# Decays spread over the partitions by a TensorE product instead of a broadcast load, and epsilon's additions placed ahead of the sums of weights

### What is the reference?

```python
def _attn_ref(q, k, v, lam):                 # blocks of 64 positions
    Dmask = np.where(rel >= 0, lam[:, None, None] ** rel[None, :, :], 0.0)
    lam_pow = lam[:, None, None] ** (pos[None, :, None] + 1)
    for b in range(nb):
        intra = np.einsum('bhij,bhjd->bhid', np.einsum('bhic,bhjc->bhij', qb, kb) * Dmask[None], vb)
        inter = np.einsum('bhid,bhde->bhie', qb * lam_pow[None], kv_state)
        out[:, :, sl] = intra + inter
        kv_state = lam_block[None, :, None, None] * kv_state + np.einsum('bhsd,bhse->bhde', kb_dec, vb)

def _moe_ref(x, w_ch1, w_ch2):               # w_ch1 512 x 2048, w_ch2 2048 x 512
    mixed = np.real(np.fft.fft(np.fft.fft(x, axis=1), axis=2))
    u = x + mixed
    mu = np.mean(u, axis=-1, keepdims=True)
    var = np.mean((u - mu) ** 2, axis=-1, keepdims=True)
    un = (u - mu) / np.sqrt(var + 1e-06)
    return u + np.maximum(un @ w_ch1, 0.0) @ w_ch2

def _moe2_ref(x, w_val, conv_w, w_out):
    gate = 1.0 / (1.0 + np.exp(-causal_conv(x, conv_w)))    # 5 taps per channel
    return gate * (x @ w_val) @ w_out
```

### What was edited?

The decays are loaded to one partition (`lam_row`). TensorE multiplies them with a row of ones (one contracted row) into a PSUM bank and VectorE copies the eight columns to `lam_all`. The product stands between the fifth and the last four warm-up products, so the number of TensorE instructions there is the same. The copies to `lam_mine` move from before the scans of the table to behind the first mask. In step 6 the two additions of epsilon for the second batch move ahead of the sums of weights of step 9.

```diff
+        lam_row = sb("lam_row", [1, H])
+        one_row = sb("one_row", [1, P])
...
-            sp.dma_start(lam_all, bass.AP(tensor=lam.tensor, offset=0, ap=[[0, P], [1, H]])).then_inc(s_lam, 16)
+            sp.dma_start(lam_row[:, :], bass.AP(tensor=lam.tensor, offset=0, ap=[[H, 1], [1, H]])).then_inc(s_lam, 16)
...
             pe.wait_ge(s_set, 1)
-            keep_warm(WARM)
+            keep_warm(WARM - 4)
+
+            pe.wait_ge(s_row, 1)
+            pe.wait_ge(s_lam, 16)
+            mm(ps[SPEC][:, 0:H], one_row[:, :], lam_row[:, :], start=True, stop=True).then_inc(s_wide, 1)
+            keep_warm(4)
             scores(0)
...
+            nc.vector.memset(one_row[:, :], 1.0).then_inc(s_row, 1)
             nc.vector.memset(u_pad[0][:, :, 0:PAD], 0.0).then_inc(s_pad, 1)
-            dve.wait_ge(s_lam, 16)
-            for par in range(2):
-                rows = slice(par * Dh, (par + 1) * Dh)
-                nc.vector.tensor_copy(lam_mine[rows], lam_all[rows, par::2]).then_inc(s_mine, 1)
+            dve.wait_ge(s_wide, 1)
+            nc.vector.tensor_copy(lam_all, ps[SPEC][:, 0:H]).then_inc(s_all, 1)
...
             dve.wait_ge(s_eye, 1)
+            dve.wait_ge(s_all, 1)
...
             mask(0)
 
+            for par in range(2):
+                rows = slice(par * Dh, (par + 1) * Dh)
+                nc.vector.tensor_copy(lam_mine[rows], lam_all[rows, par::2]).then_inc(s_mine, 1)
             dve.wait_ge(s_mine, 2)
...
                     tokens_lo()
+                if st.m == 6:
+                    add_eps(2)
+                    add_eps(3)
                 if seven(st.m + 3):
                     combine_weights(st.m + 3)
...
-                if st.m == 6:
-                    add_eps(2)
-                    add_eps(3)
```

More of the change, by code:

```diff
@@ L211, in program @@
         s_lam, s_seq, s_hid, s_cw = (sem(n) for n in ("s_lam", "s_seq", "s_hid", "s_cw"))
+        s_row, s_wide, s_all = (sem(n) for n in ("s_row", "s_wide", "s_all"))
         s_one, s_eye, s_mine, s_tab, s_qpow, s_set = (
```

### Where does the old version spend its time?

One profiled execution on the slowest core, in us unless ns is written; L12 is line 12 of the kernel. 1 busy time (PEld: TensorE's weight loads), 2 busy tenths in 40 slices (PEclk: granted clock), 3 DMA queues, 4 the chain that ended last, 5 costly groups with the idle time before them and its releaser, 6 DMA issues.

```text
span 429.3 us, 6828 instructions
## 1 busy us (share of the span) xinstructions
PE 418.6 (98%) x2626; PEld 353.9 (82%) x2626; DVE 280.7 (65%) x451; ACT 186.9 (44%) x354; POOL 211.1 (49%) x139
## 2 busy tenths in 40 slices
PE   7899999999999999699999999999999999999997
PEld 6788888788888888589898988888788888888886
DVE  5658989759346579938667642526998859669400
ACT  2255842584203457464554442264254342624212
POOL 2543431443886396847797794445645428300000
PEclk9999999999999999989999999999999999999999
DMA  7996701430421121333222333221321221002022
GB/s 223 364 327 225 251 3 33 145 118 9 141 98 40 61 99 49 98 99 96 102 98 68 121 108 100 103 93 52 131 67 47 98 98 50 0 2 98 0 99 98
DMA packets 14863, 44.09 MB, mean 103 GB/s; under 512 B 1904, under 2 KB 2160, under 8 KB 14832
## 3 DMA queue, kind: packets, MB, share of 16 engines
q1 hardware_dynamic: 14832, 43.67, 30.0%
HBM read 40.52 MB, written 3.15 MB: 102 GB/s over the span
## 4 chain that ended last, share of the span: by engine, by line
PE 83%; DVE 11%; DMA 2%; SPq 1%; issue 1%; ACT 1%
PE ps L732 8%; PE ps L733 8%; PE ps L734 8%; PE ps L661 6%; PE ps L669 6%; PE ps L662 6%; PE ps L674 3%; PE ps L676 3%; PE ps L675 3%; PE ps L840 3%; PE ps L839 3%; PE ps L838 3%; PE ps L816 3%; PE ps L817 3%; PE ps L818 3%; PE ps L568 2%
## 5 line engine op out<-in xcount | busy, mean ns | idle before, releaser
L984 ACT ACTIVATE hh<-ps 128x512 fp32r<-128x512 f32 x32 | 18.8, 601 | 88.4 <-PE ps L669 88.4
L1358 DVE SCALAR_TENSOR_TENSOR hl<-ps,hh 128x512 fp32r<-128x512 f32 x32 | 21.6, 687 | 49.1 <-ACT hh L984 49.1
L1442 DVE SCALAR_TENSOR_TENSOR xT<-u_pad,cw,xT 128x768 f32<-128x768 f32 (+2 forms) x48 | 52.6, 1163 | 0.0
L1595 POOL TENSOR_TENSOR w2l_b<-raw_b,w2h_b 128x1024 fp32r<-128x1024 f32 x12 | 30.6, 2550 | 32.3 <-ACT w2h_b L947 32.3
L1595 POOL TENSOR_TENSOR w2l_a<-raw_a,w2h_a 128x1024 fp32r<-128x1024 f32 x12 | 31.1, 2593 | 29.9 <-ACT w2h_a L947 26.4
L732 PE MATMUL ps<-hh,w2h_b 128*128 128x512 f32 x96 | 38.5, 401 | 0.0
L733 PE MATMUL ps<-hl,w2h_b 128*128 128x512 f32 x96 | 38.4, 400 | 0.0
L734 PE MATMUL ps<-hh,w2l_b 128*128 128x512 f32 x96 | 38.3, 399 | 0.0
L732 PE MATMUL ps<-hh,w2h_a 128*128 128x512 f32 x96 | 37.8, 394 | 0.0
L734 PE MATMUL ps<-hh,w2l_a 128*128 128x512 f32 x96 | 37.5, 391 | 0.0
L733 PE MATMUL ps<-hl,w2h_a 128*128 128x512 f32 x96 | 37.5, 390 | 0.0
(11 more groups left out here) (252 smaller groups left out, 1190.9 us busy)
## 6 DMA issues: line engine op xcount, KB each, us to landing
raw_a<-in_mlp SPq DMA_DIRECT2D x25, 512.0 KB, 3.6
raw_b<-in_mlp SPq DMA_DIRECT2D x23, 512.0 KB, 3.5
chunks<-in_qkv SPq DMA_DIRECT2D x12, 512.0 KB, 6.6
chunks<-in_qkv SPq DMA_DIRECT2D x22, 256.0 KB, 5.8
out<-out_sb SPq DMA_DIRECT2D x11, 256.0 KB, 2.0
raw_a<-in_val SPq DMA_DIRECT2D x2, 512.0 KB, 3.7
raw_b<-in_out SPq DMA_DIRECT2D x2, 512.0 KB, 4.8
seq_c<-const_seq SPq DMA_DIRECT2D x1, 768.0 KB, 7.5
```

The costliest lines, as they stand in the source:

```text
L984: nc.scalar.activation(hh[:, slot, j], ps[j][:, :], ACT.Relu).then_inc(s_hh, 1)
L1358: stt(hl[:, slot, j], ps[j][:, :], 0.0, hh[:, slot, j].bitcast(F32), ALU.max, ALU.subtract).then_inc(s_hl, 1)
L1442: stt(xT[:, b, r, tok], u_pad[b][:, r, PAD - d + tok.start:PAD - d + tok.stop], cw[:, K - 1 - d, r:r + 1], xT[:, b, r, tok], ALU.mult, ALU ...
L1595: tt(lo, raw_, hi.bitcast(F32), ALU.subtract).then_inc(s_w2l, 1)
```

### What were the times without the change?

| what | before |
|---|---|
| time, median of 3 | 430.7 us (429.87 to 431.29) |
| time of the profiled execution | 431.07 us |
| its span | 429.3 us |
| TensorE busy (PE) | 418.6 us, 98% |
| weight loads (PEld) | 353.9 us, 82% |
| VectorE busy | 280.7 us, 65% |
| ScalarE busy | 186.9 us, 44% |
| GpSimd busy | 211.1 us, 49% |

### Did it help?

Change in run time: -0.54%.

| | before | after |
|---|---|---|
| median of 6 runs | 430.33 us (429.87 to 431.29) | 428.44 us (427.35 to 428.65) |
| profiled execution | 431.07 us, span 429.3 us | 427.35 us, span 425.6 us |
| TensorE busy | 418.6 us | 418.0 us |

The ratio is 0.9946, with a 95% interval of 0.9931 to 0.9961: 1.7 to 3.0 us faster. The two spans lie 3.7 us apart, more than the medians (1.9 us), because the profiled execution of before (431.07 us, not one of the six) was slower than five of its six, and that of after was the fastest. Which part of the 3.7 us every execution has is what the experiments had to find.

The account below looks back on a forecast made before the run. The prediction took the kernel to be bound by TensorE, busy 418.6 of 429.3 us. From 430.7 us it took 2.7 us kept at step 8 and 0.3 us at the head: 427.7 us, range 426.0 to 429.5.

Parts of the forecast that it names:

- The hole and its second price: Before step 8's third product: TensorE idles 3.4 us for epsilon's additions, then loses 1.6 us at half clock.
- The additions fit into blocked time: VectorE's queue: both additions (1.01 us) fit into time the sums spent blocked; the sums still end near 180.0 us.
- Not all is kept, because of ScalarE's inverse root: Step 8: root still ends near 186.45 us; TensorE waits 1.1 and 1.9 us, keeping 2.7 of 5.2 us.
- The head gives 0.3 us: Kernel start: one row of decays replaces a read to 128 partitions; chunks start earlier, giving some 0.3 us.
- The rival ending: Two new short holes cost 1.6 us and the late row delays masks: 430.7 or 431.0 us; slower overall 0.03.

Follow-up runs that it names:

- the fastest version: Epsilon's additions ahead of the sums of weights and ScalarE's inverse root early, against the kernel before: 426.04 us with the changed head, ratio 0.9891.

### Why was the prediction right, and where its size was off?

The main cause of the gain is the place of epsilon's additions in VectorE's queue. Moved alone, they took the kernel to 427.81 us against 430.79 us beside it; the changed head alone took 430.92 us, with an interval from 0.3 us faster to 0.9 us slower. In the traces the part behind the head shrank by 2.5 us: 1.0 us of it is waiting, 1.5 us the half clock that followed the wait.

- **The hole and its second price: right, but the price varies.** TensorE had waited 3.4 us for the additions, because VectorE ran them behind sums of weights, one of which took 2.58 us instead of 0.41 us while GpSimd subtracted. It then ran at a granted clock of 0.50, its level of 1.2 GHz, from 181.9 to 185.3 us. The prediction read 3.2 us of that and priced it at 1.6 us; the whole of it is 1.7 us. With the hole filled by twelve products whose results nobody used (0.7 us of waiting stayed), the clock stayed at 1.00, the kernel took 428.95 us against 430.33 us, and the span from the fourth chunk's scores on was 1.5 us shorter. The Trainium skill, page "TensorE: Matmul & The Clock Gate", section "What's actually happening", says that the throttled state is the default and that activity releases it; this trace agrees: idleness was filled with work, and the clock stayed up. The single trace hid how uneven the price is. Of 43 executions of the kernel before, 5 kept a mean clock of 1.000 (median 429.23 us), 26 had 0.996 as the traced one (430.40 us) and 12 had 0.992 (431.55 us). So the same hole cost nothing more, 1.2 us more or 2.3 us more, and a good part of the scatter of before comes from it.
- **The additions fit into blocked time: right.** They took 1.00 us, and the first sum behind them took 0.63 us where it had taken 1.56 us, so the sums ended as before, 0.3 us behind GpSimd's subtraction for the second of them. The additions read one operand, from PSUM, and were not slowed beside GpSimd; the second sum reads two tensors of SBUF and took 2.62 us. The Trainium skill, page "VectorE: DVE Perf Modes", section "Two Vector instructions with no wait between them", states that an operation with two SBUF inputs reads the second through an interface shared with GpSimd; these two numbers agree with it.
- **Not all is kept, because of ScalarE's inverse root: right, though the waits do not add up.** The prediction expected 5.2 us to be freed, then waits of 1.1 and 1.9 us behind ScalarE's inverse root, and 2.7 us kept. But 5.2 - 1.1 - 1.9 is 2.2 us. The 2.7 us came from another reading, the time at which VectorE's chain would let TensorE resume (192.0 instead of 194.7 us), and that reading was right. Between the first product of step 8 and the second layer's first product of step 8, 18.63 us had gone (176.02 to 194.65 us) and 16.04 us go now (174.83 to 190.87 us): 2.6 us kept. The waits are 0.2 and 1.6 us, so 4.4 us were freed and not 5.2 us: TensorE waited 0.15 us for a low part from GpSimd and ran its products slightly slower than was summed. With the root moved into ScalarE's idle time both waits vanished and the kernel took 426.04 us, against 428.42 us for the changed kernel on the same chip. So ScalarE's order held the rest.
- **The head gives 0.3 us: not borne out.** This is the term that was mis-sized. The changed head alone measured 1.0007 of before (0.9992 to 1.0021), and on the fastest version the old head and the changed one took 426.39 and 426.04 us, on different chips, the same against the kernel before beside them (0.9899 and 0.9891). The prediction counted the 128 small reads as time that the chunks would win, and it said that the TensorE product replaces four warm-up products. It replaces none: all nine stay and the product is a tenth, after the fifth, and the description of the change ahead of the prediction has this wrong too. There the weight loads idle 0.22 us, and the product takes 0.5 us for eight columns. In three of four traces with the changed head TensorE ran at half rate until 7.9, 9.9 and 10.0 us; without a product in the warm-up none of six had it beyond 6.8 us. Adding the old broadcast load to the changed kernel gave 428.60 us, no clear loss, though on another chip than the 428.42 us.
- **The sum.** 430.7 - 2.7 - 0.3 = 427.7 us was forecast and 428.44 us measured. The forecast gain was 3.0 us, the measured one 1.9 us, and 2.4 us when the changed kernel ran again. The 0.3 us of the head are part of what is missing. Another part may be that the 2.7 us were read from an execution with the half clock (431.07 us), while the median of before is 430.33 us and some executions never paid for the clock. How much each part has, the runs do not split. The traces of before and after alone would have suggested 1.16 us for the head: the fourth chunk's scores started at 17.29 and 16.13 us. The changed kernel's next trace had them at 17.22 us; the first was chance.

The rival ending (two new short holes costing half clock again) did not come. In the changed kernel's second trace, whose clock records are there, the 20 us from 175 to 195 us that hold both waits were granted 1.00; so were all executions without the hole, at 0.999 or 1.000.

### What carries over to other kernels?

A short operation that TensorE waits for belongs ahead of long ones in its engine's queue, above all where the long ones are blocked by another engine: here 1.0 us of additions, moved by two calls, was worth 2.5 us in the traces. Then look at who is idle before the next wait: an activation chain of 4.3 us moved into 2.8 us of ScalarE's idleness gave another 2 us, and 426.0 us in all, faster than both kernels of the study. Look at the mean granted clock of every execution, not of one: before a hole is priced by a single trace, see how often its half clock comes (38 of 43 times here). Before a head is tuned by one trace, compare traces from a mark behind it: the rest of the span repeated within 0.2 us, the head only within 1.5 us.

### What did the runs show that was not expected?

A thin product in the warm-up can delay TensorE's full rate by microseconds. With nine products of ones in a row the first scores took between 1.16 and 1.90 us in six traces. With a product of one row and eight columns after the fifth, they took 2.04 to 2.08 us in six traces of seven. The seventh had 1.16 us and was the fastest run of its kernel.

The column of the granted clock prints 1.00 for these first microseconds in all traces, but it has nothing to go by there: the clock records of thirteen traces begin only where the rate rises, and the fourteenth, the first of the changed kernel, has none. By these records the full rate came between 4.1 and 6.8 us with the unbroken warm-up, and between 7.9 and 10.2 us in the six slow traces with the product. The durations say the same.

With the product after six warm-ups the rate rose at 4.5 us and the first scores took 1.16 us, in its one trace. The weight loads idled the same 0.2 us before the product there, so idleness is not what set the two apart. As the changed head, too, had one early trace in four, whether the sixth product or chance did it is not shown.

The Trainium skill, page "TensorE: Matmul & The Clock Gate", section "What's actually happening", says that the number of slow products at the start differs from run to run; the traces agree, with full rate from somewhere between 4.1 and 10.2 us.

None of this moved the time of the kernel beyond its scatter. The fourth scores started between 16.1 and 17.6 us either way: with the early full rate TensorE mostly waited for chunks, and in the three traces that were slowest to reach it (9.9 to 10.2 us) it waited for none and came there no later than 17.3 us.
